# Moving the 256-column pass within the fills of a token-mixing MoE kernel

### Which function is being tuned?

```python
w = softmax(weight_gen, axis=-1)              # (4, 4096, 8 heads, 7 taps)
out[b, s, h, :] = sum_k w[b, s, h, k] * x_pad[b, s + k, h, :]   # x: (4, 4096, 192)
x = out.reshape(16384, 192)
h = x @ w_in                                  # 192 -> 2048
g = h * clip(h + 3, 0, 6) / 6
return g @ w_out                              # 2048 -> 192
```

### Which lines change?

The order of the five passes in a fill is altered. In second fills the 256-column pass, until now the last, is the first; in first fills it is the second, behind a 512-column pass that starts the accumulation of the whole bank. The other four keep their order. The separate function that does the first two first fills of the program is not touched. No operand, wait or count of instructions is altered.

```diff
         if d % HALF_DUOS == 0:
             pe.wait_ge(s.xt_lo_ready, inputs_split(q, d // HALF_DUOS))
-        for i, (upper, lower) in enumerate(zip(products(q, 2 * d, 0), products(q, 2 * d + 1, 1))):
+        passes = list(zip(products(q, 2 * d, 0), products(q, 2 * d + 1, 1)))
+        for i, (upper, lower) in enumerate(passes[:1] + passes[-1:] + passes[1:-1]):
             nc.tensor.matmul(*upper, start=(i == 0), stop=False)
             ins = nc.tensor.matmul(*lower, start=(i == 0), stop=False)
         ins.then_inc(s.filled_first, 1)
...
         pe.wait_ge(s.filled_first, duos_filled(q, d))
         passes = list(zip(products(q, 2 * d + 1, 0), products(q, 2 * d, 1)))
+        passes = passes[-1:] + passes[:-1]
         for i, (upper, lower) in enumerate(passes):
             ins_upper = nc.tensor.matmul(*upper, start=False, stop=(i == len(passes) - 1))
```

### What does the profiler show before the change?

The page is one execution under the profiler, slowest core; times in us unless marked ns, Lnnn a source line. Parts: engine busy times, 40 slices in busy tenths (PEclk is TensorE's granted clock), DMA queues, the critical chain, the costliest instruction groups (busy, mean ns, idle before and its releaser), DMA issues.

```text
span 1149.2 us, 33881 instructions
## 1 busy us (share of the span) xinstructions
PE 1129.2 (98%) x13504; PEld 1114.5 (97%) x13504; DVE 786.9 (68%) x1419; ACT 665.2 (58%) x1273; POOL 784.3 (68%) x530
## 2 busy tenths in 40 slices
PE   7899999999999999999999999999999999999997
PEld 5799999999999999999999999999999999999997
DVE  7877766677767677666776767667676676666664
ACT  3555655656656556555655656556566556565554
POOL 5995987678675787757777576786757877576000
PEclk9999999999999999999999999999999999999999
DMA  9013031311303122031311213112031310211100
GB/s 239 10 43 99 28 82 31 97 41 41 81 16 97 41 78 60 22 75 41 97 41 41 70 27 97 41 55 74 22 83 41 89 49 26 63 41 41 43 15 15
DMA packets 57833, 65.97 MB, mean 57 GB/s; under 512 B 8399, under 2 KB 50895, under 8 KB 55883
## 3 DMA queue, kind: packets, MB, share of 16 engines
q1 hardware_dynamic: 57803, 65.55, 21.9%
HBM read 41.14 MB, written 24.38 MB: 57 GB/s over the span
## 4 chain that ended last, share of the span: by engine, by line
PE 95%; POOL 2%; DVE 2%; DMA 0%; ACT 0%; issue 0%; SPq 0%; DVEq 0%; POOLq 0%; ACTq 0%
PE sums L749 47%; PE work L719 15%; PE work L730 14%; PE work L731 9%; PE work L720 8%; PE sums L752 2%; POOL pool_prod L261 1%; POOL pool_acc L263 1%; DVE stage L644 1%; DMA x_first<-x_dram 0%; DVE g_lo L561 0%; POOL pool_acc L254 0%; DVE w_out L626 0%; DVE work L556 0%; ACT g_hi L460 0%
## 5 line engine op out<-in xcount | busy, mean ns | idle before, releaser
L749 PE MATMUL sums<-w_out,g_hi 64*128 64x384 f32 x4096 | 684.8, 351 | 3.7 <-DVE g_lo L561 3.3
L752 PE MATMUL sums<-w_out,g_lo 64*128 64x192 f32 x4096 | 635.8, 247 | 1.2 <-issue 1.2
L749 PEld LDWEIGHTS sums<-w_out,g_hi 64*128 64x128 f32 x4096 | 593.8, 184 | 8.5 <-DVE g_lo L561 4.8
L752 PEld LDWEIGHTS sums<-w_out,g_lo 64*128 64x128 f32 x4096 | 591.7, 187 | 0.0
L556 DVE SCALAR_TENSOR_TENSOR work<-relu,work 128x512 f32<-128x512 f32 x512 | 331.2, 692 | 300.3 <-ACT relu L455 299.5
L455 ACT ACTIVATE relu<-work 128x512 f32<-128x512 f32 x512 | 279.5, 601 | 314.8 <-PE work L731 311.3
L460 ACT CAST g_hi<-work 128x512 fp32r<-128x512 f32 x512 | 300.7, 587 | 82.3 <-DVE work L556 79.6
L561 DVE TENSOR_TENSOR g_lo<-work,g_hi 128x512 fp32r<-128x512 f32 x512 | 330.2, 687 | 14.1
L263 POOL TENSOR_TENSOR pool_acc<-pool_acc,pool_prod 128x768 f32<-128x768 f32 x155 | 288.3, 1860 | 0.0
L261 POOL TENSOR_TENSOR pool_prod<-x_in,w_soft 128x768 f32<-128x768 f32 x150 | 233.7, 1558 | 0.2
L719 PE MATMUL work<-xt_a,w_in 64*128 64x512 f32 x762 | 221.8, 397 | 3.4 <-DVE g_lo L561 2.3
(11 more groups left out here) (61 smaller groups left out, 1001.4 us busy)
## 6 DMA issues: line engine op xcount, KB each, us to landing
x_in<-x_dram SPq DMA_DIRECT2D x60, 336.0 KB, 5.7
turned_dram<-stage SPq DMA_DIRECT2D x30, 384.0 KB, 2.3
out_dram<-x_first SPq DMA_DIRECT2D x120, 96.0 KB, 1.8
stage<-turned_dram SPq DMA_DIRECT2D x120, 64.0 KB, 2.0
stage<-turned_dram SPq DMA_DIRECT2D x120, 32.0 KB, 1.8
w_raw<-weight_gen_dram SPq DMA_DIRECT2D x60, 56.0 KB, 5.9
w_out_raw<-moe_w_out_dram SPq DMA_DIRECT2D x1, 1152.0 KB, 14.4
x_first<-x_dram SPq DMA_DIRECT2D x2, 384.0 KB, 6.0
```

Source lines behind the costliest of these rows:

```text
L749: nc.tensor.matmul(t.sums[n][:, 0:2 * D], t.g_hi[rows, m % G_SLOTS, n * P:(n + 1) * P], t.w_out[rows, j, :], start=(j == 0 and part == 0), ...
L752: ins = nc.tensor.matmul(t.sums[n][:, D:2 * D], t.g_lo[rows, m % G_SLOTS, n * P:(n + 1) * P], t.w_out[rows, j, 0:D], start=False, stop=las ...
```

### What were the times without the change?

| what | value |
|---|---|
| time, median of 3 runs | 1151.33 us (1150.45 to 1151.61) |
| time of the profiled execution | 1150.99 us |
| its span | 1149.2 us |
| mean granted TensorE clock | 0.999 |
| TensorE matmul busy | 1129.2 us (98%) |
| TensorE weight load busy | 1114.5 us (97%) |
| VectorE busy | 786.9 us (68%) |
| ScalarE busy | 665.2 us (58%) |
| GpSimd busy | 784.3 us (68%) |
| passes of 256 columns in first fills (lines 719 and 720) | 254 duos |
| passes of 256 columns in second fills (lines 730 and 731) | 256 duos |

### Faster or slower?

The kernel now needs 0.62% more time.

| | before | after |
|---|---|---|
| time, median | 1151.47 us (1150.45 to 1152.05, 4 runs) | 1158.77 us (1157.34 to 1158.93, 4 runs) |
| ratio to before | | 1.0062, 95% interval 1.0049 to 1.0075 |
| profiled execution, its span | 1150.99 us, 1149.2 us | 1157.34 us, 1155.6 us |

The change makes the kernel 7.3 us slower, outside the predicted range of 1143 to 1157 us.

A forecast was written before the change was run, and what follows sets the result against it. The prediction took TensorE to bound the kernel; in second fills an excess of about 0.02 us only changes place and first fills stay unchanged, summing to zero: 1150.5 us, range 1143 to 1157 us.

The forecast's parts named there:

- TensorE bounds the kernel and no other engine enters: Whole kernel: 95% of the chain that ended last is TensorE's own work; other engines' later ends should not matter.
- Behind a 192-column pass there is an excess of 0.02 us: Behind a 192-column pass, weights late: 384-column pass takes 0.19 us against 0.17, first 512-column pass 0.25 instead of 0.23.
- The 256-column pass inherits the excess, the 512-column pass loses it, and the sum is zero: Second fills, likeliest case: about 0.02 us moves from the first 512-column pass to the 256-column pass; no net change.
- In first fills nothing moves: First fills: a 512-column pass still follows the 192-column one, the 256-column pass stands between long ones; no change.
- The way to the slower side: Second fills: loads fall further behind, 512-column pass keeps its excess, 256-column pass gains 0.02 us, times 256; slower chance 0.26.

### Why was the prediction wrong?

The main cause of the 7.3 us is that TensorE's passes take longer once the 256-column pass has left the last place of its fill: TensorE is busy for 999 of 1000 us in both kernels at the same granted clock of 1.00, and a duo of two tiles takes 30.1 ns more, 256 times. The place right behind a 192-column pass is not needed for it. With the pass moved to the first place in second fills alone, right behind a 192-column pass, the kernel took 1159.4 us; with it moved to the second place in first fills alone, between 512-column passes, it took 1157.7 us. Either half of the change brings most or all of the loss by itself, and the two do not add. The first place in second fills does count when first fills are altered too: with only the first two passes of second fills exchanged, the changed kernel went from 1158.8 to 1153.6 us.

- **TensorE bounds the kernel and no other engine enters: right.** The chain is 95% TensorE's before and after, and the idle time before its 384-column passes, the largest of a group, was 3.7 us before and 3.8 after.
- **Behind a 192-column pass there is an excess of 0.02 us, since the weights come late: right in size, and the reason fits.** With the 192-column passes widened to 256 columns, the 512-column pass behind them took 231 instead of 253 ns. A 192-column pass keeps its row half for 108 ns, from load start to load start, before and after the change. The Trainium skill, page "TensorE: Matmul & The Clock Gate", section "LDWEIGHTS (loading the stationary operand)", gives the time of a load as columns over 1.2 in ns, by which an estimate for 128 columns is 107 ns. The 108 ns from load to load agree with it; the record of a single load lasts 184 ns.
- **The 256-column pass inherits the excess, the 512-column pass loses it, and the sum is zero: this step failed.** The 256-column pass rose by 28.1 ns (113.4 to 141.5), the first 512-column pass fell by 18.6 (252.5 to 233.9): 9.5 ns lost instead of 0. The other three 512-column passes of the fill lost 7.3 ns together, and the 384-column pass behind gained 4.1. A second fill is 12.7 ns longer with that pass.
- **In first fills nothing moves: this step failed too.** They became 10.8 ns longer, mostly by their later 512-column passes (686.3 to 698.2 ns for the three), although no 256-column pass stands behind a 192-column one there.
- **The way to the slower side, at 1156.5 us, had the wrong mechanism.** The 512-column pass was to keep its excess; it lost nearly all of it.

What the prediction missed in both places is that the last place was the best of those tried, and that a pass's time is not set by its neighbours alone. Moved from the last place to the fourth in all fills, far from any 192-column pass, the 256-column pass cost 6 ns a fill, 13 ns a duo. The rest of the 30 ns is not a price of single places: with the pass first in second fills alone, untouched first fills took 0.94 and 0.97 us in turn; with the pass second in first fills alone, the upper row half ran at 4.35 us a duo and the lower, with the same order, at 4.37. And with the 192-column passes widened to 256 columns, so that no pass is shorter than a load, the new order still cost 14.2 ns a duo (3.8 us). So about half of the loss does without passes shorter than a load. That this half is the price of leaving the last place fits the 13 ns, but the fills and multiplies in which it stood were not the same ones, so this is argued and not shown.

What TensorE carries from one fill to the next is still open. It is not the distance between the two row halves: the kernel before had the same fill times with them in step to 4 ns, early in its first round, and 0.15 us apart, and slower kernels had them either way. Nor is it a wait on another engine. No run here shows which part of the engine holds it. The 256-column pass also differs from the others in that it writes two blocks of 128 columns where they write a whole bank; no run altered that, so it is not shown that its shortness is what counts.

### What carries over to other kernels?

Where TensorE is full and streams passes of unequal length, the order of the passes is worth some tenths of a per cent, and prices of single neighbours do not add up to it. Move a short pass next to another short one only with a measurement; of the places tried here its best was the last of its fill, between a long pass and the multiply. A sum of zero made of terms of 20 ns, read from rows with a resolution of 10 ns, says nothing of an effect of 30 ns in 4346: average the starts over all repetitions before forecasting "no change".

### What did the hardware show that I had not expected?

- A row half of TensorE runs in one of several steady sequences. In the kernel with only first fills altered the two halves, with the same passes, differed by 27 ns a duo and kept that for many duos, until the change from one half of the round to the other brought them together again.
- The steady duos differ by whole steps. Read to the ns in the middle of each half of a round, a duo of the kernel before took 4346 or 4347 ns. With the 256-column pass in the fourth place in one kind of fill it took 6.7 ns more, in both kinds 13.3, and with first fills alone altered 26.7 in the slow row half: one, two and four steps of 6.7 ns. With second fills alone altered two duos in turn took 66.7 ns more together, ten steps, and in the changed kernel most such pairs took 53.3 more, eight. Prices that come in whole steps need not add up; why there are steps is not shown.
- The two halves hold no common order. In the kernel before, the lower pass of a pair, second in the program, started 0.2 us ahead of the upper one, and with altered first fills alone the distance grew from 0.06 to 0.14 us in three duos. The Trainium skill, page "TensorE: Matmul & The Clock Gate", section "Part 3: Packing small matmuls — row/col tiling", says that matmuls are in program order in start and end; the recorded starts in these traces do not agree, for matmuls in different row halves.
- With 64 more columns in each 192-column pass, a third more, the kernel took 1172.2 us: they cost 20.7 us instead of the 57 us of their columns. That fits passes that already kept their row half for 108 ns, from load start to load start, and went to 117.
